# x and the reciprocals of the MLP's first block are loaded earlier in SyncE's list, and the entry into the MLP has other waits

## The edit

SyncE loads x and reciprocals of block 0 inside step 14, after it has stored the reciprocals of the first batch alone; the loads of block 1 come before the store of the last reciprocals. To allow for that, the reciprocals of the first twelve pairs are computed after step 12 and turned after step 13, one step earlier, and the loop over the steps ends one turn earlier, with two more steps written out. GpSimd runs `split_x(0)` before its step 16 instead of behind it. VectorE computes the last reciprocals before it takes the last product. GpSimd and ScalarE wait for `rt_done` in place of the stores of x and reciprocals; VectorE has the wait for the stores of x at its first gate, and ScalarE the wait for the stores of the reciprocals at its first write to `y_sb`. TensorE waits for the identity before its first turning instead of before its first product.

```diff
@@ -57,7 +57,7 @@
 TURN_USERS = [w for w in PE_STEP if w[0] in "GT"]
 GROUP_TILES = {"G0": (0, 1), "G1": (2, 3), "G4": (4,)}
 RING = (0, 1, 2, 3, 4, 0, 1, 2, 3)
-LOOP = (1, 7)
+LOOP = (1, 6)
 EARLY = 12
 
 
@@ -305,7 +305,7 @@
                 sp.dma_start(wout_raw[:, bass.ds(n, 1), :],
                              w_out[bass.ds(n * P, P), :].rearrange("(a p) m -> p a m", p=P)).then_inc(w_out_loaded, 16)
 
-            def step(n, m):
+            def first_half(n, m):
                 if real(n + 1):
                     move_qk(0, n + 1, 1 - m)
                 if real(n):
@@ -316,6 +316,8 @@
                     store_x(0, n - 1)
                 if real(n + 1):
                     move_qk(1, n + 1, 1 - m)
+
+            def second_half(n, m):
                 if real(n + 2):
                     load_raw(1, n + 2)
                 if real(n):
@@ -324,6 +326,10 @@
                     store_x(1, n - 1)
                 if real(n):
                     load_v(1, n)
+
+            def step(n, m):
+                first_half(n, m)
+                second_half(n, m)
 
             load_raw(0, 0)
             sp.dma_start(rope_t[:], rope).then_inc(rope_loaded, 16)
@@ -368,25 +374,29 @@
                 rows = out[bass.ds(b * TB, TB), :].rearrange("(t p) n -> p t n", p=P)
                 sp.dma_start(rows, y_sb).then_inc(y_stored, 16)
 
-            step(2 * LOOP[1], 0)
-            sp.wait_ge(rope_done[0], PAIRS)
-            sp.wait_ge(rope_done[1], PAIRS)
+            step(12, 0)
+            step(13, 1)
+            first_half(14, 0)
+            store_r(0)
             for e in range(2):
+                sp.wait_ge(rope_done[e], PAIRS)
                 sp.wait_ge(x_stored[e], 32 * PB)
             load_x(0)
-            for b in range(EARLY // PB):
+            sp.wait_ge(r_stored, 64)
+            load_r(0)
+            second_half(14, 0)
+            for b in range(1, EARLY // PB):
                 store_r(b)
-            step(2 * LOOP[1] + 1, 1)
+            step(15, 1)
+            step(16, 0)
+
+            load_x(1)
             sp.wait_ge(r_stored, 64 * (EARLY // PB))
-            load_r(0)
-            step(2 * LOOP[1] + 2, 0)
-
+            load_r(1)
             store_r(BATCHES - 1)
             for e in range(2):
                 sp.wait_ge(x_stored[e], 32 * PAIRS)
             sp.wait_ge(r_stored, 64 * BATCHES)
-            load_x(1)
-            load_r(1)
             with sp.Fori(2, NB) as b:
                 load_x(b)
                 load_r(b)
@@ -446,7 +456,7 @@
             rotate(1, 0, 0)
             rotate(0, 1, 1)
             rotate(1, 1, 1)
-            for n in range(PAIRS + 1):
+            for n in range(15):
                 step(n, n % 2)
 
             def split_x(b):
@@ -468,12 +478,13 @@
                 nc.gpsimd.tensor_tensor(wout_lo[:, c, :], wout_raw[:, c, :], wout_hi[:, c, :].bitcast(F32),
                                         ALU.subtract).then_inc(w_out_split, 1)
 
+            step(15, 1)
             split_x(0)
+            step(16, 0)
             pool.wait_ge(w_out_loaded, 16 * FT)
             for e in range(2):
                 pool.wait_ge(pv_done[e], PAIRS)
-                pool.wait_ge(x_stored[e], 32 * PAIRS)
-            pool.wait_ge(r_stored, 64 * BATCHES)
+            pool.wait_ge(rt_done, 6)
             for c in range(12):
                 split_w_out(c)
             split_x(1)
@@ -591,6 +602,8 @@
                     if not real(p):
                         continue
                     if word[0] in "GT":
+                        if isinstance(n, int) and n == 0:
+                            pe.wait_ge(id_loaded, 16)
                         wait_turn_banks(word, n)
                         if word == "TQ":
                             turn_tails(p, turn_pair(word, m))
@@ -603,22 +616,22 @@
                         else:
                             p_times_v(side_of(word), p, score_buf(word, m))
 
-            pe.wait_ge(id_loaded, 16)
             for n in range(2 * LOOP[0]):
                 step(n, n % 2)
             with pe.Fori(*LOOP) as i:
                 for m in range(2):
                     step(2 * i + m, m)
-            step(2 * LOOP[1], 0)
+            step(12, 0)
+            step(13, 1)
             for word in TURN_USERS[-2:]:
-                wait_taken(word, 2 * LOOP[1])
+                wait_taken(word, 13)
             turn_reciprocals(0, range(0, 4), 0, 0)
             turn_reciprocals(0, range(4, 8), 0, 1)
             turn_reciprocals(0, range(8, 9), 1, 0)
             for half in range(3):
                 pe.wait_ge(rt_taken, half + 1)
-            step(2 * LOOP[1] + 1, 1)
-            step(PAIRS, PAIRS % 2)
+            for n in range(14, PAIRS + 1):
+                step(n, n % 2)
             for word in ("G0b-", "G1b-", "G4b-"):
                 wait_taken(word, PAIRS - 1)
             turn_reciprocals(1, range(0, 4), 0, 0)
@@ -782,6 +795,8 @@
 
                 if due(b):
                     act.wait_ge(y_stored, 16 * b)
+                else:
+                    act.wait_ge(r_stored, 64 * BATCHES)
                 for t in range(2):
                     act.wait_ge(y_done, 2 * b + t + 1)
                     nc.scalar.activation(y_sb[:, t, :], ps_y[:, t, :], ACT.Copy).then_inc(y_taken, 1)
@@ -796,8 +811,7 @@
 
             for e in range(2):
                 act.wait_ge(pv_done[e], PAIRS)
-                act.wait_ge(x_stored[e], 32 * PAIRS)
-            act.wait_ge(r_stored, 64 * BATCHES)
+            act.wait_ge(rt_done, 6)
             one_block(0)
             one_block(1)
             with act.Fori(2, NB) as b:
@@ -885,6 +899,8 @@
                     if word[0] == "S":
                         row_max(word, p, m)
                     elif word[0] == "V":
+                        if isinstance(n, int) and n == PAIRS:
+                            reciprocals(1)
                         take_x(word, p, m)
                     elif word == "TQ":
                         take_tails(p, m)
@@ -896,12 +912,12 @@
             with dve.Fori(*LOOP) as i:
                 for m in range(2):
                     step(2 * i + m, m)
+            step(12, 0)
             reciprocals(0)
-            step(2 * LOOP[1], 0)
+            step(13, 1)
             take_reciprocals(0)
-            step(2 * LOOP[1] + 1, 1)
-            step(PAIRS, 0)
-            reciprocals(1)
+            for n in range(14, PAIRS + 1):
+                step(n, n % 2)
             take_reciprocals(1)
 
             def cap(b, c):
@@ -928,7 +944,12 @@
                 nc.vector.tensor_tensor(gl[:, c, :], h_sb[:, c, :], gh[:, c, :].bitcast(F32),
                                         ALU.subtract).then_inc(g_split, 1)
 
-            for c in range(4):
+            cap(0, 0)
+            for e in range(2):
+                dve.wait_ge(x_stored[e], 32 * PAIRS)
+            dve.wait_ge(r_stored, 64 * (EARLY // PB))
+            gate(0, 0)
+            for c in range(1, 4):
                 cap(0, c)
                 gate(0, c)
             with dve.Fori(1, NB) as b:
```

## What the kernel has to compute

```python
q_rot, k_rot = (rotate(q), rotate(k))
scores = scale * np.matmul(q_rot, k_rot.transpose(0, 1, 3, 2))
scores = scores - np.max(scores, axis=-1, keepdims=True)
attn = np.exp(scores)
attn = attn / (np.sum(attn, axis=-1, keepdims=True) + 1e-09)
attn_out = np.matmul(attn, v)
x = np.ascontiguousarray(attn_out.transpose(0, 2, 1, 3)).reshape(B * S, H * D)
h = x @ w_in                                   # 512 -> 2048
sp = np.where(h > 20.0, h, np.log1p(np.exp(np.minimum(h, 20.0))))
g = h * np.tanh(sp)
y = g @ w_out                                  # 2048 -> 512
```

## The kernel as it stood

| quantity | value |
|---|---|
| time, median of 3 runs | 663.26 us (662.82 to 665.83) |
| the profiled execution | 664.93 us, span 663.1 us |
| mean granted TensorE clock | 0.989 of full |
| busy | PE 631.3 us (95%), PEld 519.1, DVE 335.3 (51%), ACT 423.9 (64%), POOL 251.4 (38%) |
| the chain that ended last | PE 90%, DVE 4%, ACT 2%, DMA 2% |

### Profiler output for the unedited kernel

One profiled execution on the slowest core, in us unless ns is written; L12 is line 12 of the kernel. 1 busy time (PEld: TensorE's weight loads), 2 busy tenths in 40 slices (PEclk: granted clock), 3 DMA queues, 4 the chain that ended last, 5 costly groups with the idle time before them and its releaser, 6 DMA issues.

```text
span 663.1 us, 14591 instructions
## 1 busy us (share of the span) xinstructions
PE 631.3 (95%) x5330; PEld 519.1 (78%) x5330; DVE 335.3 (51%) x573; ACT 423.9 (64%) x687; POOL 251.4 (38%) x204
## 2 busy tenths in 40 slices
PE   3899999999999869799999999999999999999998
PEld 1566666666665549688999899889988998999896
DVE  3677777777678732653352442524343324334321
ACT  2787777877777624447757667575665666665762
POOL 3866977677877149970210300302102103010000
PEclk9899999999999998989999999999999999999999
DMA  6576766676665422020120300201202002000000
GB/s 205 168 208 201 243 187 183 216 220 203 180 201 167 138 70 64 0 64 1 47 51 0 96 0 32 63 0 34 61 32 63 0 32 63 0 32 0 23 9 32
DMA packets 42761, 59.53 MB, mean 90 GB/s; under 512 B 4304, under 2 KB 32080, under 8 KB 42736
## 3 DMA queue, kind: packets, MB, share of 16 engines
q1 hardware_dynamic: 42736, 59.20, 30.1%
HBM read 42.60 MB, written 9.51 MB: 79 GB/s over the span
## 4 chain that ended last, share of the span: by engine, by line
PE 90%; DVE 4%; ACT 2%; DMA 2%; issue 1%; POOL 1%; SPq 1%; DVEq 0%; POOLq 0%
PE ps_s L527 13%; PE ps_s L575 12%; PE ps_y L660 10%; PE ps_h L640 10%; PE ps_y L661 10%; PE ps_h L642 10%; PE ps_h L641 10%; PE ps_y L662 10%; PE ps_t L554 6%; DVE h_sb L918 1%; DVE gl L928 1%; DMA rope_t<-rope 1%; PE ps_t L564 1%; DMA x_rec<-reciprocals 1%; DVE gh L926 0%
## 5 line engine op out<-in xcount | busy, mean ns | idle before, releaser
L640 PE MATMUL ps_h<-xb_h,win_hi 128*128 128x256 f32 x576 | 164.2, 285 | 2.1 <-POOL xb_l L462 2.1
L918 DVE TENSOR_TENSOR h_sb<-h_sb,m_sb 128x1024 f32<-128x1024 f32 x36 | 58.2, 1617 | 211.3 <-ACT m_sb L779 211.3
L641 PE MATMUL ps_h<-xb_l,win_hi 128*128 128x256 f32 x576 | 164.1, 285 | 0.0
L642 PE MATMUL ps_h<-xb_h,win_lo 128*128 128x256 f32 x576 | 164.1, 285 | 0.0
L842 DVE TENSOR_SCALAR_CACHE_REDUCE minus_s<-ps_s 128x576 f32<-128x576 f32 x144 | 106.2, 753 | 41.7 <-PE ps_s L527 41.0
L715 ACT ACTIVATE prob<-minus_s,neg_max 128x576 f32<-128x576 f32 x128 | 97.9, 768 | 35.1 <-DVE minus_s L842 34.9
L660 PE MATMUL ps_y<-wout_hi,gh 128*128 128x512 f32 x288 | 113.1, 393 | 5.0 <-DVE gl L928 5.0
L527 PE MATMUL ps_s<-qk_b,qk_a 64*128 64x288 f32 (+1 forms) x320 | 102.0, 449 | 15.2 <-DMA id_f<-identity 11.5
L640 PEld LDWEIGHTS ps_h<-xb_h,win_hi 128*128 128x128 f32 x576 | 111.7, 194 | 3.0 <-issue 2.3
L661 PE MATMUL ps_y<-wout_lo,gh 128*128 128x512 f32 x288 | 112.9, 392 | 0.0
L662 PE MATMUL ps_y<-wout_hi,gl 128*128 128x512 f32 x288 | 112.5, 391 | 0.0
(11 more groups left out here) (46 smaller groups left out, 916.8 us busy)
## 6 DMA issues: line engine op xcount, KB each, us to landing
raw<-qk_in SPq DMA_DIRECT2D x32, 576.0 KB, 4.6
v_st<-v_in SPq DMA_DIRECT2D x32, 160.0 KB, 2.4
qk_b<-qk_a SPq DMA_DIRECT2D x32, 144.0 KB, 2.5
x_transposed<-xt SPq DMA_DIRECT2D x64, 72.0 KB, 3.1
x_raw<-x_transposed SPq DMA_DIRECT2D x9, 512.0 KB, 4.3
x_rec<-reciprocals SPq DMA_DIRECT2D x18, 256.0 KB, 5.0
win_raw<-w_in SPq DMA_DIRECT2D x16, 256.0 KB, 4.7
wout_raw<-w_out SPq DMA_DIRECT2D x16, 256.0 KB, 4.6
```

Source lines behind the costliest of these rows:

```text
L640: nc.tensor.matmul(o, wh, xb_h[:, c, :], start=(c == 0), stop=False)
L641: nc.tensor.matmul(o, wh, xb_l[:, c, :], start=False, stop=False)
L642: mm = nc.tensor.matmul(o, wl, xb_h[:, c, :], start=False, stop=(c == KC - 1))
```

## A guess before measuring

The prediction took TensorE to bound the kernel on both sides of the border between the stages. Its sum was 663.3 - 4.1 (idle time) - 2.6 (clock) = 656.6 us, with a range of 654.4 to 659.2 us.

## Measured

New time over old: 0.9872, so faster.

| | before | after |
|---|---|---|
| median | 663.25 us (662.82 to 665.83, 4 runs) | 654.86 us (654.70 to 656.74, 4 runs) |
| ratio | | 0.9872, 95% interval 0.9841 to 0.9903 |
| profiled execution | 664.93 us, span 663.1 us | 654.70 us, span 652.9 us |
| mean granted clock | 0.989 | 0.997 |
| busy PE | 631.3 us (95%) | 626.6 us (96%) |

The kernel became 8.4 us faster by the medians. The two spans lie 10.2 us apart, 1.8 us more, and that surplus has a place of its own, shown further down.

What follows compares the result with a forecast made beforehand.

Steps and rivals of the forecast that it cites:

- The first hidden product starts 4.1 us earlier: At the border between the stages: TensorE's waits for the last reciprocals and the split of x go, 4.1 us less.
- The clock gives 2.6 us more: Start of the hidden layer: without idle time before it, the first 5.5 us run in about 2.9, 2.6 us less.
- The wait for the second gate stays as it is and nothing is lost behind it: Inside the MLP: the gate's chain moves with the first hidden pairs, the 5.05 us wait stays, the shift reaches the end.
- one microsecond for work of GpSimd and VectorE meeting elsewhere: GpSimd's and VectorE's work meets in other places than before, which may add or take one microsecond.
- Nothing happens in the attention: Before the border: no term was given; the sum took only 4.1 and 2.6 us, from the border on.
- The other side: Attention: SyncE's wait in step 14 delays V or weights, TensorE stalls five to eight microseconds, clock falls, 664.5 us; slower: 0.03.

## Review

### Why the prediction was right

The forecast was 656.6 us with a range of 654.4 to 659.2 us; measured were 654.86 us, near the lower end of the range, a gain of 8.4 us where 6.7 were forecast. The forecast had two terms, an idle time that goes (4.1 us) and a low clock that goes with it (2.6 us). Both came as said, 4.4 and 2.4 us in the traces. The rest, 1.6 us once the chance fall of the clock at 23 us is taken out, lies inside the attention, where the forecast had nothing.

**The main cause.** The gain comes from the reciprocals of the first MLP block lying ready in SBUF when the attention ends, with the split of x done from them. In the kernel before, their load was issued at 235.53 us. GpSimd waited 5.27 us for it, and TensorE idled 2.03 us for the last reciprocals and 2.07 us for the split at the border, the stretch from the last product of the attention to the first of the hidden layer. With the load of these reciprocals and the split of x put back in the new kernel and nothing else, TensorE waited 4.04 us again, the clock fell to 0.50 again, and the kernel took 662.72 us. By the ratios (0.9976 against 0.9872) this part carries 6.9 of the 8.4 us, with an estimated interval of 4.4 to 9.4; the traces show 5.2 us of it from the last product of the attention on. The load of x isn't part of it: before, it was issued at 218.90 us.

**The first hidden product starts 4.1 us earlier.** Right: from the start of the attention's last product to the first hidden product it took 7.88 us before and 3.48 us after, 4.4 us less. The surplus is that TensorE's rows overlap a little where there is no wait. Both halves of this are needed. With the load of block 0's reciprocals and the split of x put back, computing the last reciprocals early gave nothing. With only the last reciprocals put back behind VectorE's last copy, the border had 1.14 us of idle time and was 1.2 us longer; the kernel took 657.89 us.

**The clock gives 2.6 us more.** Right, with 2.4 us: the hidden layer of block 0 took 25.7 us of TensorE before and 23.3 us after. That it is the idle time which costs the clock was tested with the start of the hidden layer left where it was: with TensorE kept busy by 34 products that nobody reads, the clock stayed at 1.00, the layer took 23.3 us, and the kernel took 660.9 us, 3.4 us less than the 664.26 us of the kernel before, run again beside it. The Trainium skill, page "TensorE: Matmul & The Clock Gate", section "What's actually happening", says that a gate in front of the array passes half of the clock's pulses when TensorE has been idle and all of them again once it has been busy for a while. By that rule the filled stretches should keep 2.4 GHz, and the trace agrees: 1.00 there, 0.50 (1.2 GHz) with the gaps open.

**The wait for the second gate stays as it is and nothing is lost behind it.** Half right. (The second gate is the second of four chunks of block 0's gate, for which TensorE waits before it goes on with the output.) The forecast allowed one microsecond for work of GpSimd and VectorE meeting elsewhere, and it came with both signs. The wait shrank from 5.05 to 4.07 us, because the eight VectorE operations from the first cap (the minimum with 20, ahead of the gate) to the second gate took 15.3 us before and 14.2 after. The later half of the block gave it back. The timeline of VectorE after, third and fourth chunk:

```profile
280.47 1.56 DVE L934 TENSOR_TENSOR h_sb<-h_sb,m_sb 128x1024 f32<-128x1024 f32 x1 [5.87 <-ACT m_sb L792]
282.06 1.67 DVE L942 CAST gh<-h_sb 128x1024 fp32r<-128x1024 f32 x1
283.77 3.30 DVE L944 TENSOR_TENSOR gl<-h_sb,gh 128x1024 fp32r<-128x1024 f32 x1
...
293.55 1.23 DVE L934 TENSOR_TENSOR h_sb<-h_sb,m_sb 128x1024 f32<-128x1024 f32 x1 [5.87 <-ACT m_sb L792]
294.81 0.69 DVE L942 CAST gh<-h_sb 128x1024 fp32r<-128x1024 f32 x1
295.53 1.22 DVE L944 TENSOR_TENSOR gl<-h_sb,gh 128x1024 fp32r<-128x1024 f32 x1
```

From the second gate to the fourth (the end of the last row, 296.75 us) it takes 24.9 us after and 22.9 before. The second half of block 0's output, whose last quarter waits for it, takes 12.2 us instead of 11.1, the length that it has before and in every later block. So the two together come to nearly nothing: 1.2 us won by the first half of the output (the wait and a little clock), 1.2 us lost by the second. That they cancel is luck; with the load of the reciprocals put back, the wait was 3.61 us and the second half kept its 11.1 us.

**Nothing happens in the attention.** This was tacit in the forecast's sum, which started from the border, and it was the term that was missing. The attention's last product starts 3.44 us earlier after. This divides into four parts.

- 0.5 us: the first product no longer waits for the identity.
- 1.8 us: a fall of the clock at 23 us that the profiled execution of before had and that of after had not. It came and went in the other kernels without regard to the change, so it belongs to the pair of traces and not to the change.
- 0.6 us: TensorE waits 1.41 us for VectorE before, at the step where the reciprocals of the first twelve pairs are computed, and 0.83 us after. This isn't the change's own either: it depends on what GpSimd does when VectorE comes, for with the same new place of these reciprocals, but the load of block 0's reciprocals late, TensorE waited 1.90 us there.
- 0.5 us: it arises before these reciprocals are computed, where the loop over the steps has ended one turn earlier. From VectorE's copy at 172.10 us to the one at 185.40 it takes 13.30 us after, and 13.77 before. The two other kernels with the shorter loop take 13.30 and 13.29 us there, the two without it 13.76. What in the loop costs this was not traced.

By the runs, 1.6 us (interval 0.2 to 3.0) are left for all parts together but the load of the reciprocals and the split. They aren't simply the 1.6 us of the attention: in the trace of the kernel with these two put back, 1.5 us of gain lie behind the first hidden product. The identity's wait alone gave 0.11%, with an interval from -0.08 to 0.29%. How the rest divides stays open: moving the reciprocals of the first twelve pairs or shortening the loop alone was not run.

**The other side, a stall inside the attention of five to eight microseconds by SyncE's new wait.** It didn't occur. SyncE issued the stores of the first batch's reciprocals from 213.2 us, the load of x at 214.9 and that of the reciprocals at 215.7 us, so the wait for the stores held it for less than half a microsecond. The last slices of V and of the weights were there when they were asked for: no wait for a DMA stands in TensorE's rows from 200 us to the border. The one such wait in this stretch is in the kernel with the load of the reciprocals put back, 0.89 us for V before the last product, where TensorE waits 0.7 us for ScalarE otherwise.

### What to carry to other kernels

At the border of two stages, look for the engine whose first job of the new stage waits for a load, and ask whether that load's data were ready much earlier and only its place in the issuing queue is late. Price the idle time of TensorE twice, once as it stands and once for the clock if it falls behind it (here 4.4 and 2.4 us; one gap of 1.14 us left the clock up), and keep in mind that moving one of two successive waits alone may give nothing. When two traces differ by more than the medians, compare them event by event from the start and look for a stretch of low clock that the change can't have touched before you credit the change with it.

### What the runs showed of the hardware

The clock of TensorE fell to 0.50 at the border behind gaps of 2.03 and 2.07 us, with only the nine products between them that turn the reciprocals (a stationary operand of four columns), behind gaps of 1.82 and 2.07 us (there it fell inside the second gap), and in one gap of 4.04 us. One gap of 1.14 us left it at 1.00. At 23 us it fell in three of six profiled executions, and each such fall cost 1.7 to 1.8 us; in five of the six TensorE had been busy for 2.20 to 2.25 of the 4 us from 20 to 24, and in three of these five it fell.

A small VectorE addition, 128x108 elements read from one SBUF operand and written in place, took 0.21 to 1.41 us in the six kernels. The two rows below are of the kernel with the load of the reciprocals put back, VectorE and GpSimd at the same time:

```profile
188.38 1.41 DVE L882 TENSOR_SCALAR sum_all<-sum_all 128x108 f32<-128x108 f32 x1
```

```profile
186.95 2.77 POOL L419 TENSOR_TENSOR raw<-raw,rope_t 128x576 f32<-128x576 f32 x2 [3.44 <-DMA raw<-qk_in]
```

The second of the two GpSimd operations started at 188.31 us, 0.07 us before the addition, and ended at 189.72 us; the addition ended at 189.79 us. In all six kernels it ended 0.07 or 0.08 us behind the GpSimd operation that it met, whenever it had started, so 1.2 of the 1.41 us, what it took beyond the shortest, are put down to waiting for GpSimd. The Trainium skill, page "SBUF — State Buffer", section "SBUF: two separate sides", tells of a pair of ports that VectorE in some modes and GpSimd take from each other for a whole instruction; this trace agrees, with 1.2 us of waiting. The row of the gate that computes the low part of g behaves alike: in the rows of after above it took 3.30 us from 283.77 us, when GpSimd multiplied a later block's x by its reciprocals until 285.99 us, and 1.22 us at 295.53 us, when GpSimd had nothing to do.
